# Batch 0 of an attention front end with VectorE's sums one head later, chunk 0's attention steps moved by halves, and both heads' local scores of a pair in one group

## The diff under test

- Batch 0, VectorE: the softmax sums of a head come one head later, behind the row maxima of the next head.
- Batch 0, TensorE: two more filler matmuls (`keep_warm`) before a transposition, ahead of its wait for ScalarE's copies.
- Batch 0, weights: the first two groups of raw weights are loaded behind the values of pairs 1 and 2 (they were loaded behind pair 1's queries and keys and pair 3's); ScalarE makes the high parts of 0, 2, 4 and 4 units in the four pairs (it was 2, 2, 4, 2), GpSimd the low parts of 6 units (it was 8), and the others follow in chunk 0.
- Batches 1 to 3: the local scores of the second head of a pair follow directly on the first head's, in 3 tiles in the rest of bank X and 2 tiles in bank Z behind the downsampled scores. VectorE masks both heads together, in three instructions instead of two.
- Chunk 0: the steps of the attention on TensorE stand up to a whole step later than before for some pieces (`PE_WHERE_FIRST`), and a local score of the second head up to a step earlier; the other engines' table is not touched.

```diff
--- before.py
+++ after.py
@@ -31,10 +31,10 @@
 NEG = -1.0e9
 U1, U2 = 2 * F1, 3 * F2
 UP = 2
-UP_HIGH = (0, 2, 4, 8, 10)
+UP_HIGH = (0, 0, 2, 6, 10)
 U_HIGH = 14
-U_LOW = 13
-U_EARLY = UP * PAIRS
+U_LOW = 11
+U_EARLY = UP * (PAIRS - 1)
 BANK = 12
 GU = 4
 SC = 3
@@ -61,6 +61,7 @@
 WQ = WIN - 2 * REACH
 NW = -(-S // WQ)
 TP = NW // 2
+TX = 512 // WIN - TP
 Q0 = [WQ * w if w < NW - 1 else S - WIN for w in range(NW)]
 K0 = [max(q - REACH, 0) if w < NW - 1 else S - WIN for w, q in enumerate(Q0)]
 FIRST = [WQ * w - Q0[w] for w in range(NW)]
@@ -224,7 +225,8 @@
         lag = 1
         qk, vw, vd, prob, probd, qkd, od = (buffers[name][0:1] * PAIRS for name in ("qk", "vw", "vd", "prob", "probd", "qkd", "od"))
         vg = [buffers["vg"][0:1] * 2] * PAIRS
-        sl, sd = [X[:, 0:TP * WIN]] * 2, [Z[0:QT, 0:2 * SD]] * 2
+        sl, sd = [X[:, 0:TP * WIN], X[:, TP * WIN:512]], [Z[0:QT, 0:2 * SD]] * 2
+        rest = Z[:, 2 * SD:2 * SD + (TP - TX) * WIN]
         pt, ptd, pv = X[:, 0:3 * P], Z[0:QT, 0:2 * SD], [X, Z]
         qk_in, vw_in, vg_in = ([sem(f"{name}_in")] * PAIRS for name in ("qk", "vw", "vg"))
 
@@ -236,6 +238,7 @@
     const_in = sem("const_in")
     g_in = sem("g_in")
     masked = sem("masked")
+    masked_part = sem("masked_part")
     setup = sem("setup")
     setup_dve = sem("setup_dve")
     zeroed = sem("zeroed")
@@ -397,13 +400,15 @@
 
 
     PE_STEPS = ("scores0", "local1", "downsampled1", "transposes0", "transposes1", "values")
-    PE_WHERE = (((1, 0), (2, 0), (3, 0), (4, 0), (4, 1), (5, 0)),
-                ((5, 1), (6, 0), (6, 1), (7, 1), (8, 0), (8, 1)),
-                ((9, 0), (9, 1), (10, 0), (11, 1), (12, 0), (12, 1)),
-                ((13, 0), (13, 1), (14, 0), (15, 0), (16, 0), (16, 1)))
-
-
-    PE_WHERE_FIRST = (((1, 0), (2, 0), (3, 0), (4, 1), (5, 0), (5, 1)),) + PE_WHERE[1:]
+    PE_WHERE = (((1, 0), (1, 0), (3, 0), (4, 0), (4, 1), (5, 0)),
+                ((5, 1), (5, 1), (6, 1), (7, 1), (8, 0), (8, 1)),
+                ((9, 0), (9, 0), (10, 0), (11, 1), (12, 0), (12, 1)),
+                ((13, 0), (13, 0), (14, 0), (15, 0), (16, 0), (16, 1)))
+
+
+    PE_WHERE_FIRST = (((1, 0), (1, 0), (3, 1), (4, 1), (5, 0), (5, 1)),
+                      ((6, 0), (6, 0), (7, 0), (8, 0), (8, 1), (9, 0)),
+                      ((9, 1), (9, 1), (10, 1), (11, 1), (12, 0), (12, 1)), PE_WHERE[3])
 
     BESIDE_STEPS = ("down_qk", "less_max0", "exps", "copy_pt0", "copy_pt1", "copy_down")
     BESIDE_WHERE = (((-1, 1), (0, 0), (1, 1), (2, 1), (3, 1), (4, 1)),
@@ -451,10 +456,10 @@
                 load_groups_of_values(Wide, 0, j, s)
             if j:
                 load_values(Wide, 0, j - 1)
-            if j == 1 or j == PAIRS - 1:
-                load_group(w1, j // 2, GU * (j // 2), j // 2)
+            if j >= 2:
+                load_group(w1, j - 2, GU * (j - 2), j - 2)
         load_values(Wide, 0, PAIRS - 1)
-        for g in range(UP * PAIRS // GU, 2 * BANK // GU):
+        for g in range(PAIRS - 2, 2 * BANK // GU):
             load_group(w1, g, GU * g, g)
         sp.dma_start(gcol[:, :], rms_g).then_inc(g_in, 16)
 
@@ -600,10 +605,10 @@
             value_sums(Wide, 0, j)
             normalise(Wide, 0, j, 0)
             if j:
-                unit_low(UP * j)
+                unit_low(UP * (j - 1))
             normalise(Wide, 0, j, 1)
-            for u in range(UP * j + (j > 0), UP * j + UP):
-                unit_low(u)
+            if j:
+                unit_low(UP * (j - 1) + 1)
 
         def batch(b, units=((0, 0),) * PAIRS):
 
@@ -635,7 +640,7 @@
                 g.tensor_tensor(y_tile(c, t), y_tile(c, t), rinv[:, t:t + 1].to_broadcast([P, 512]), ALU.mult).then_inc(y_scaled, 1)
 
 
-        batch(1, ((3, 4), (5, 3), (4, 0), (0, 0)))
+        batch(1, ((3, 5), (5, 4), (4, 0), (0, 0)))
         with pool.Fori(2, B) as b:
             batch(b)
         def gate_sum(f, step):
@@ -858,7 +863,8 @@
                 if attention:
                     attend(c, f, 1)
                 if isinstance(c, int) and c == 0:
-                    for u in range(U_HIGH + 3 * f, min(U_HIGH + 3 * f + 3, U1)):
+                    first_high = U_HIGH + 2 * f + (f == 1)
+                    for u in range(first_high, min(first_high + (3, 1, 2)[min(f, 2)], U1)):
                         unit_high(u)
                 for n in range(first + 3 * f, first + 3 * f + 3):
                     if 0 <= n < NWP and isinstance(c, int):
@@ -1046,10 +1052,9 @@
             u = 2 * n + s
             sl = kind.sl[s].rearrange("p (t k) -> p t k", k=WIN)
             free = n - kind.lag
-            dve.wait_ge(local_scores, u + 1)
-            if kind is Narrow:
-                dve.wait_ge(pv_done, free + 1)
-                v.tensor_tensor(kind.prob[j][:, s, 0:TP, :], sl, maskb[:, :, :], ALU.add).then_inc(masked, 1)
+            if kind is Wide:
+                dve.wait_ge(local_scores, u + 1)
+            else:
                 dve.wait_ge(masked, u + 1 - 2 * PAIRS)
                 sl = kind.prob[j][:, s, 0:TP, :]
             v.tensor_reduce(lmax[:, s, :], sl, axis=AX.X, op=ALU.max).then_inc(lmax_ready, 1)
@@ -1059,6 +1064,17 @@
 
             v.memset(kind.prob[j][:, s, TP, :], 0.0)
             v.tensor_tensor(kind.prob[j][:, s, 0:TP, :], sl, lmax[:, s, :].unsqueeze(2).to_broadcast([P, TP, WIN]), ALU.subtract).then_inc(diff_ready, 1)
+
+        def mask_both(b, j):
+
+            n = PAIRS * b + j
+            prob = Narrow.prob[j]
+            dve.wait_ge(local_scores, 2 * n + 2)
+            dve.wait_ge(pv_done, n)
+            v.tensor_tensor(prob[:, 0, 0:TP, :], Narrow.sl[0].rearrange("p (t k) -> p t k", k=WIN), maskb[:, :, :], ALU.add).then_inc(masked, 1)
+            v.tensor_tensor(prob[:, 1, 0:TX, :], Narrow.sl[1].rearrange("p (t k) -> p t k", k=WIN), maskb[:, 0:TX, :], ALU.add).then_inc(masked_part, 1)
+            dve.wait_ge(masked_part, n + 1 - PAIRS)
+            v.tensor_tensor(prob[:, 1, TX:TP, :], Narrow.rest.rearrange("p (t k) -> p t k", k=WIN), maskb[:, TX:TP, :], ALU.add).then_inc(masked, 1)
 
         def down_max(kind, b, j, s):
 
@@ -1094,15 +1110,17 @@
         down_qk(Wide, 0, 0)
         for j in range(PAIRS):
             less_max(Wide, 0, j, 0)
+            if j:
+                sum_up(Wide, 0, j - 1, 1)
             if j + 1 < PAIRS:
                 down_qk(Wide, 0, j + 1)
             if j >= 2:
                 add_up(Wide, 0, j - 2)
+            less_max(Wide, 0, j, 1)
             sum_up(Wide, 0, j, 0)
-            less_max(Wide, 0, j, 1)
             if j == PAIRS - 1:
                 split_x(0, range(1))
-            sum_up(Wide, 0, j, 1)
+        sum_up(Wide, 0, PAIRS - 1, 1)
 
         def g_low(c, f):
             dve.wait_ge(ghi_ready, F1 * c + f + 1)
@@ -1114,6 +1132,7 @@
                 if what == "down_qk":
                     down_qk(Narrow, c + 1, j)
                 elif what == "less_max0":
+                    mask_both(c + 1, j)
                     less_max(Narrow, c + 1, j, 0)
                 elif what == "exps":
                     less_local_max(Narrow, c + 1, j, 1)
@@ -1368,7 +1387,7 @@
                 if s == 0:
                     pe.wait_ge(x_ready, n)
                 else:
-                    pe.wait_ge(masked, u - 2 * PAIRS)
+                    pe.wait_ge(local_scores, u)
             elif u > 1:
                 pe.wait_ge(diff_ready, u - 1)
                 keep_warm(ps[:, s, :], 1)
@@ -1379,7 +1398,10 @@
                 t_.matmul(sl, identb[:, :], maskb[:, :, :].rearrange("p t k -> p (t k)"), start=True, stop=False, skip_group_check=True)
             for w in range(NW):
                 half, t = w % 2, w // 2
-                ins = t_.matmul(sl[64 * half:64 * half + 64, t * WIN:t * WIN + WIN], q[:, Q0[w]:Q0[w] + WIN], k[:, K0[w]:K0[w] + WIN],
+                if kind is Narrow and s == 1 and w == 2 * TX:
+                    pe.wait_ge(down_scores, u)
+                tile = sl[:, t * WIN:t * WIN + WIN] if kind is Wide or s == 0 or t < TX else kind.rest[:, (t - TX) * WIN:(t - TX) * WIN + WIN]
+                ins = t_.matmul(tile[64 * half:64 * half + 64, :], q[:, Q0[w]:Q0[w] + WIN], k[:, K0[w]:K0[w] + WIN],
                                 start=kind is Narrow, stop=kind is Narrow or w >= NW - 2, skip_group_check=True)
             ins.then_inc(local_scores, 1)
 
@@ -1392,6 +1414,7 @@
             if kind is Narrow:
                 if s == 1:
                     pe.wait_ge(exp_down, u)
+                    pe.wait_ge(masked, u + 1 - 2 * PAIRS)
             elif u > 1:
                 pe.wait_ge(exp_down, u - 1)
             q, k = (kind.qkd[j][64 * s:64 * s + 64, a, :] for a in range(2))
@@ -1409,6 +1432,9 @@
             if kind is Narrow and s == 0:
                 pe.wait_ge(exp_down, u + 2)
             elif not isinstance(u, int) or u:
+                if kind is Wide and j < PAIRS - 1:
+                    pe.wait_ge(diff_ready, u + 2)
+                    keep_warm(ps[:, 1 - s, :], 2)
```

## The program it belongs to

```python
# q, k, v: (4, 8, 576, 64) f32; factor = 4
q_d, k_d, v_d = (a.reshape(B, H, S // 4, 4, D).mean(axis=3) for a in (q, k, v))
out_up = np.repeat(sm_attn(q_d, k_d, v_d), 4, axis=2)
mask = np.abs(pos[:, None] - pos[None, :]) < 4
scores = np.where(mask, scale * q @ k.T, -1e9)
out_local = softmax(scores) @ v
x = (out_up + out_local) as (2304 tokens, 512)

h = x @ w_in                       # 512 -> 2048
x = (h * np.cos(h)) @ w_out        # 2048 -> 512

xn = x / sqrt(mean(x * x) + 1e-6) * rms_g
g, val = xn @ w_gate, xn @ w_val   # 512 -> 1536
out = (silu(g) * val) @ w_out2     # 1536 -> 512
```

## Where the time went without the edit

| quantity | value |
|---|---|
| time, median of 3 (lowest, highest) | 940.59 us (940.12, 940.88) |
| time of the profiled execution | 944.37 us |
| its span | 942.4 us |
| mean granted TensorE clock | 0.987 of full |
| TensorE matmul busy | 924.0 us (98%) |
| VectorE busy | 672.2 us (71%) |
| ScalarE busy | 459.8 us (49%) |
| GpSimd busy | 341.3 us (36%) |

### Profiler output for the unedited kernel

How to read it: one execution, slowest core, us unless ns; L and a number is a source line. 1 busy time by engine, 2 the same in 40 slices (tenths; PEclk the granted TensorE clock), 3 DMA queues, 4 the chain that set the end, 5 groups by cost and what they waited for, 6 DMA issues and landing times.

```text
span 942.4 us, 18178 instructions
## 1 busy us (share of the span) xinstructions
PE 924.0 (98%) x6172; PEld 848.2 (90%) x6176; DVE 672.2 (71%) x1321; ACT 459.8 (49%) x1052; POOL 341.3 (36%) x399
## 2 busy tenths in 40 slices
PE   7888999999999999999999999999999999999998
PEld 4677888888788898898898999999999999999998
DVE  5676876777687777787787846789555888456774
ACT  4576654555455545555555523437333447233353
POOL 5885623322332247658668300360000430002410
PEclk8898999999999999999999999999999999999999
DMA  9641110211121028657766767778887888988883
GB/s 289 240 145 45 66 55 26 86 56 56 37 74 55 24 94 286 229 192 251 267 218 230 259 198 238 243 251 271 271 277 237 248 253 271 293 262 255 252 269 121
DMA packets 90341, 176.49 MB, mean 187 GB/s; under 512 B 9744, under 2 KB 12944, under 8 KB 90256
## 3 DMA queue, kind: packets, MB, share of 16 engines
q1 hardware_dynamic: 90256, 175.38, 57.4%
HBM read 137.59 MB, written 37.75 MB: 186 GB/s over the span
## 4 chain that ended last, share of the span: by engine, by line
PE 87%; DVE 4%; ACT 3%; DMA 2%; POOL 1%; issue 1%; SPq 1%; DVEq 0%; POOLq 0%; ACTq 0%
PE ps L1449 27%; PE ps L1451 26%; PE ps L1450 26%; PE ps L1382 2%; PE ps L1399 2%; PE ps L1442 1%; DMA W_raw<-w 1%; PE ps L1418 1%; PE ps L1434 1%; ACT W L758 1%; PE ps L1421 1%; DMA wsplit<-wp 1%; PE ps L1562 1%; ACT probd L726 1%; DVE ub L1194 0%
## 5 line engine op out<-in xcount | busy, mean ns | idle before, releaser
L1449 PE MATMUL ps<-xo,wu 128*128 128x384 f32 x504 | 169.5, 336 | 0.0
L1451 PE MATMUL ps<-xo,wu 128*128 128x384 f32 x504 | 168.5, 334 | 0.0
L1450 PE MATMUL ps<-xo,wu 128*128 128x384 f32 x504 | 168.5, 334 | 0.0
L1449 PE MATMUL ps<-xs,W 128*128 128x384 f32 x384 | 134.2, 349 | 1.0 <-DVE xs L1092 0.5
L1451 PE MATMUL ps<-xs,W 128*128 128x384 f32 x384 | 130.0, 339 | 0.0
L1450 PE MATMUL ps<-xs,W 128*128 128x384 f32 x384 | 129.6, 338 | 0.0
L671 POOL TENSOR_TENSOR aa<-aa 128x384 f32<-128x384 f32 x18 | 18.3, 1016 | 293.2 <-DVE opd L1292 293.2
L1449 PE MATMUL ps<-W,ring 128*128 128x512 f32 x288 | 116.7, 405 | 0.8 <-DVE ring L1109 0.8
L1451 PE MATMUL ps<-W,ring 128*128 128x512 f32 x288 | 114.1, 396 | 0.0
L1450 PE MATMUL ps<-W,ring 128*128 128x512 f32 x288 | 113.6, 395 | 0.0
L857 ACT ACTIVATE ub<-ub,consts 128x384 f32<-128x384 f32 x96 | 59.1, 616 | 89.5 <-DVE ub L1196 89.3
(11 more groups left out here) (170 smaller groups left out, 1895.5 us busy)
## 6 DMA issues: line engine op xcount, KB each, us to landing
wu<-wsplit SPq DMA_DIRECT2D x378, 256.0 KB, 3.1
wsplit<-wp SPq DMA_DIRECT2D x63, 256.0 KB, 2.6
wsplit<-wpx SPq DMA_DIRECT2D x63, 256.0 KB, 2.6
gv<-wgv SPq DMA_DIRECT2D x18, 512.0 KB, 4.3
W_raw<-w SPq DMA_DIRECT2D x8, 1024.0 KB, 14.6
qk<-qk SPq DMA_DIRECT2D x14, 576.0 KB, 4.2
vw<-vwin SPq DMA_DIRECT2D x14, 384.0 KB, 3.3
vg<-vgrp SPq DMA_DIRECT2D x26, 144.0 KB
```

The source lines that it names most:

```text
L1449: t_.matmul(dst, a_lo, b_hi, start=first, stop=False, skip_group_check=True)
L1450: t_.matmul(dst, a_hi, b_lo, start=False, stop=False, skip_group_check=True)
L1451: return t_.matmul(dst, a_hi, b_hi, start=False, stop=last, skip_group_check=True)
```

## Measured

Run time went up by 1.1%.

| | before | changed |
|---|---|---|
| time, median (lowest to highest), 4 runs each | 940.36 us (936.95 to 940.88) | 950.16 us (948.71 to 953.24) |
| ratio, 95% interval | | 1.0114 [1.0092, 1.0136] |
| profiled execution, its span | 944.37, 942.4 us | 949.21, 947.4 us |
| mean granted TensorE clock in it | 0.987 | 0.991 |
| TensorE busy | 924.0 us | 923.0 us |

The change makes the kernel 1.1% slower, 9.8 us. TensorE's work is the same, and its mean clock is even a little higher; what grew is the time in which it stands, from 18.4 to 24.4 us of the span. The profiled execution of the kernel before was one of its longer ones, 4 us over its median, so the two spans differ by 5.0 us only.

What follows compares the result with a forecast made beforehand. Batch 0 was taken as bound by a chain across engines, chunk 0 by TensorE except two waits. Gains of 2.5 + 2.5 + 2.5 us less 1.5 us gave 6 us: 934.6 us, range 929 to 941 us.

Steps and rivals of the forecast that it cites:

- the term for the joined scores: Batches 1 to 3, local scores: joining saves a change of matmul shape per pair, under 1 us over 12 pairs.
- off the path: Joined scores: one more VectorE instruction per pair, claimed not to lie on the path, so given no cost.
- Batch 0: -2.5 us: Batch 0, before the MLP's matmuls can fill TensorE: a chain across all engines, claimed to become 2.5 us shorter.
- the 1.5 us counted for that: Start of batch 0's chain: later weight group and two ScalarE high parts gone, about 1.5 us off.
- backlog: Batch 0: GpSimd's backlog, with ScalarE's moved units, takes back some of the gain; no size of its own.
- what that execution had lost: Batch 0: filler matmuls may hold the clock, which stood at half from 18 to 29 us; no separate size.
- -2.5 us for the waits: Chunk 0, TensorE: steps moved by half remove most of two waits, 1.5 us for exponentials and 1.6 us for XY.
- -2.5 us for the clock: Chunk 0, 63 to 88 us: half clock behind the waits loses about 5 us; half or more comes back.
- The way to the other side: Chunk 0: six units ready, not eight, and late sums make a new wait; clock falls longer, about 944 us; slower 0.11.

## Review

### Why the prediction was wrong

The forecast was 934.6 us, faster; it came out 950.16 us, slower by 9.8 us. **The main cause is the joined local scores.** Put alone into the kernel before they make it 10.7 us slower (949.85 against 939.15 us, ratio 1.0102 [1.0061, 1.0144]); taken alone out of the changed kernel they give all of the loss back (938.69 us, ratio to before 0.9987 [0.9966, 1.0009]).

**The step that failed** is the term for the joined scores. It counted what they save on TensorE, under 1 us (no run shows that saving by itself), called VectorE's additional instruction "off the path", and put the wait for both heads at nothing. VectorE is busy 71% of the span, but in the step in which a pair begins its stream is the path. Joined, the wait for the second head's scores and two more masks stand in VectorE's stream ahead of the MLP's product of that step. This is pair 0 of chunk 0 with the scores apart (all other parts of the change in place):

```profile
55.30 0.56 DVE L1199 TENSOR_SCALAR ub<-ps 128x384 f32<-128x384 f32 x1 [0.94 <-PE ps L1459]
55.90 0.55 DVE L1201 SCALAR_TENSOR_TENSOR ub<-ub,ps 128x384 f32<-128x384 f32 x1
56.56 0.49 DVE L1055 TENSOR_TENSOR prob<-ps,maskb 128x320 f32<-128x320 f32 x1
57.09 0.49 DVE L1058 TENSOR_REDUCE lmax<-prob 128x5 f32<-128x320 f32 x1
...
58.68 0.54 DVE L1207 SCALAR_TENSOR_TENSOR ub<-ps,ub 128x384 f32<-128x384 f32 x1
```

and this is the changed kernel at the same place:

```profile
55.99 0.56 DVE L1213 TENSOR_SCALAR ub<-ps 128x384 f32<-128x384 f32 x1 [0.94 <-PE ps L1477]
56.58 0.55 DVE L1215 SCALAR_TENSOR_TENSOR ub<-ub,ps 128x384 f32<-128x384 f32 x1
58.62 0.49 DVE L1074 TENSOR_TENSOR prob<-ps,maskb 128x320 f32<-128x320 f32 x1 [1.48 <-PE ps L1404]
59.02 0.35 DVE L1075 TENSOR_TENSOR prob<-ps,maskb 128x192 f32<-128x192 f32 x1
59.41 0.29 DVE L1077 TENSOR_TENSOR prob<-ps,maskb 128x128 f32<-128x128 f32 x1
59.62 0.48 DVE L1060 TENSOR_REDUCE lmax<-prob 128x5 f32<-128x320 f32 x1
...
61.19 0.54 DVE L1221 SCALAR_TENSOR_TENSOR ub<-ps,ub 128x384 f32<-128x384 f32 x1
```

VectorE idles 1.48 us until the second head's 20 matmuls are through, and then masks both heads. From the step's first instruction to its product it takes 5.20 us (61.19 - 55.99) instead of 3.38 us (58.68 - 55.30). Of these 1.8 us the wait makes 1.4 (the first mask starts 2.04 us behind the instruction ahead of it, not 0.66) and the two masks 0.5 (1.00 us from the first mask to the row maxima, not 0.53). The second head's scores now lie in the bank that the first mask reads, and the kernel makes the first mask wait for them too. The Trainium skill ("PSUM — Partial Sum Buffer", on bank collisions) states that two engines may not touch one bank of one quadrant at once, reads included; no run here shows it, for every kernel kept the wait.

In chunks 1 and 2 it is the same. In their third pairs and their fourth the step takes 4.86 us instead of 3.35 to 3.55, and VectorE idles 0.96 us ahead of the first mask, where with the scores apart it doesn't idle. This is chunk 1's third pair in the changed kernel:

```profile
203.06 0.49 DVE L1074 TENSOR_TENSOR prob<-ps,maskb 128x320 f32<-128x320 f32 x1 [0.96 <-PE ps L1404]
...
204.06 0.48 DVE L1060 TENSOR_REDUCE lmax<-prob 128x5 f32<-128x320 f32 x1
```

About 1.0 us of the lateness is the wait and 0.5 us the masks.

The late product does two things. First, TensorE waits for it with an MLP matmul: 2.6 us once in chunk 0, where it was 0.8 us with the scores apart. The clock falls to half behind this wait (0.50 from 63 to 66 us); with the scores apart it stays at 1.00 from 50 to 70 us. Second, the next step's cosine and the exponentials behind it come late on ScalarE, and TensorE stands at the downsampled scores in all eight pairs of chunks 1 and 2, 5.9 us in all instead of 2.3. In chunk 1's first pair, whose product starts at 159.34 us, the cosine (L862), the load of the exponentials' table and the scores are these:

```profile
160.97 0.62 ACT L862 ACTIVATE ub<-ub,consts 128x384 f32<-128x384 f32 x1 [0.53 <-DVE ub L1215]
...
161.70 1.28 ACT L731 ACT_TABLE_LOAD   x1
...
163.87 0.71 PE L1422 MATMUL ps<-qkd 64*72 64x144 f32 x4 [1.52 <-ACT probd L731]
```

Behind this wait too the clock is at half (0.51 from 165 to 168 us). With the scores apart it is full from 150 to 350 us.

By stage, from the profiled executions of the changed kernel and of that with the scores apart: chunk 0 takes 99.2 against 95.4 us, chunks 1 and 2 take 193.3 against 187.3 us. Moving the downsampled scores half a step later in chunks 1 and 2 brought these back to 187.9 us and the kernel to 944.98 us, so the path in them is the one named. With the scores apart, two dummy instructions that put VectorE's first mask of a pair off by 1.1 us on average cost 4.8 us in chunks 1 and 2 (943.62 us for the kernel): lateness of VectorE alone is enough there. How the loss divides between the wait for both heads and the longer masking no run shows, since neither was taken away alone; the rows give the wait two thirds or more of the lateness. In chunk 0 the dummy instructions cost 0.2 us only, where the joined scores cost 3.8. In the changed kernel's trace TensorE's waits there for the product and for the exponentials are 3.2 us longer than with the scores apart, and half clock follows one of them; this part rests on the rows.

**Batch 0: -2.5 us was forecast, and it was a loss by itself.** The weight transfer and the two units left the chain, as forecast, but the 1.5 us counted for that didn't come. In the kernel before, the transpositions of pair 0's second head start at 19.41 us, behind one filler matmul; in the changed kernel they start at the same time, behind four:

```profile
17.73 1.89 PE L1379 MATMUL ps<-warm 128*128 128x512 bf16 x4
19.41 0.85 PE L1444 MATMUL ps<-ident,prob 128*128 128x128 f32 x3
```

In all five traces with the new batch 0 they start at 19.3 to 19.4 us, in the three with the old one at 17.8, 17.9 and 19.4 us. Further on, GpSimd now makes the low part of unit 4 one pair later, behind a normalisation, and the MLP's first matmuls of step 2 wait 2.75 us for it, with the clock near half behind (0.60 from 45 to 48 us); the "backlog" was named and priced too low. With this part alone the kernel took 944.79 us, 5.6 us more than before (ratio 1.0064 [1.0041, 1.0088]). Up to this wait the new batch 0 is level with the old one: the values of its third pair start at 38.4 to 38.6 us in three traces of the new one and at 37.7 and 38.4 us in two of the old. Those of the fourth start at 50.7 to 50.8 and at 47.7 to 47.8 us. The wait was not taken away alone, so that it makes these 3 us is read from the traces. Beside chunk 0's halves this part costs less: 938.69 us with both against 936.49 us with the halves alone, 1.5 us by the ratios (0.9987 and 0.9971), and the intervals overlap, so here a loss isn't shown.

The clock between 20 and 30 us was 0.92 to 0.99 in four of the five traces with the new part and 0.52 in the fifth; with the old one it was 0.50, 0.73 and 1.00. In the two old traces in which it held longer batch 0 ends at 48.6 and 48.5 us; the new one ends at 51.5 us or later in all five. The 51.8 us of the profiled execution of before, at half clock from 18 to 29 us, was not its typical case, and the forecast took what that execution had lost for something to win.

**Chunk 0's halves: -2.5 us for the waits and -2.5 us for the clock was forecast; -3.8 us was measured by the medians, -2.7 us by the ratio** (936.49 against 940.31 us, 0.9971 [0.9953, 0.9989]). The direction and the mechanism were right, the size about half or three quarters of it: the waits for XY and for the exponentials go, 3.4 us, and the clock no longer falls near 80 us. But in the trace of the halves alone TensorE waits 2.4 us more for the low parts of VectorE's products, and the clock falls behind that, near 66 us.

**The way to the other side** was named as late weight units with a new wait, at about 944 us. Batch 0's part did that by itself, with 944.79 us, but it was not what made the kernel 950 us.

### What to carry to other kernels

An engine that is busy 71% on average can be the path in the step that matters: before its instructions are moved forward or a wait is widened, read its stream in that step and count what stands behind it, here 1.5 us of lateness in most pairs and 1.8 us in the first. Joining two producers into one group saves little where the consumer could have begun on the first. A dummy instruction put in to stand for another has to be looked up in the trace before its price is used: those here were meant to take 0.64 us and took 1.1 us. And where the executions of a kernel differ by several us by its clock, one trace's half-clock stretches are not a gain to be had; compare medians, one part of the change at a time.

### What was not expected of the hardware

- TensorE's clock fell to half, 1.2 GHz, behind waits of 1.5 to 2.6 us in a stretch that was otherwise busy: in the changed kernel busy 1.13 of 3 us from 60 to 63 us, then 0.50 for the next 3 us and 0.99 for the 3 us after. The same wait doesn't always do it. With the two dummy instructions TensorE waits 1.52 us at 158 us and 1.52 us at 253 us, and only behind the second is the clock down (0.66 from 255 to 258 us); a wait of 0.94 us stands 4 us ahead of the first and one of 1.40 us ahead of the second. Executions of one kernel differ by it: the kernel before took 936.87 us at a mean clock of 0.996 and 946.15 us at 0.985 on the same chip. The Trainium skill ("TensorE: Matmul & The Clock Gate", Part 1) states that the throttled state is the default and that activity releases it. These rows agree: TensorE was busy for all of the 3 us at 0.50, and the clock came back.
- ScalarE's change from the cosine's table to the exponentials' is on the delayed path, 1.28 us in each of the rows read; the Trainium skill ("ScalarE: Activation LUTs", What ACT_TABLE_LOAD costs) gives about 1283 ns for the load, which agrees, and about 1380 ns of drain beside it, which the trace does not show: in the changed kernel and in that with the scores apart the exponential starts 0.01 to 0.02 us behind the load's end, and the load 0.01 to 0.02 us behind the instruction before it.
